# First two tiles of the second expert layer built from the tokens of seven experts, in a fused attention and two-layer MoE kernel

## What was changed

The first two tiles (EARLY_TILES = 2) belong to expert 0 and take only tokens of layer 1's first seven turns, whose gating is complete while turn 7 is still being computed. The parts of the change:

- The gating of the 21 columns is cut in pieces, which stand between DVE's `s1_low` (the low parts of the hidden blocks, L1049) and `w_low` instructions of turn 7, from its third hidden block on.
- `rank_early` and `sum_early` on PE and `early_slots` and `early_list` on DVE list expert 0's first 512 tokens among these columns: 2 and 21 small matmuls, and 12 rank operations, three of 96 elements and two of 1536 on DVE.
- The records (gate weights and token numbers) are stored in two parts, 21 columns and 3. POOL fetches tiles 0 and 1 after the first part.
- The rest of the gating, the ranks, the full list (now 68 slots instead of 64, one `tile_val` and `row_hot` for both picks instead of two) and the tables of tiles run in DVE's list between its work for tiles 0 and 1. `rank_all` stands in tile 0's first output half, `sum_slots(0)` after tile 1's first quarter and `sum_slots(1)` after its last.
- `spare` is 512 minus the number of expert 0's early tokens, if that is positive; it is added to expert 0's count, so that slots which the early tiles leave empty are counted.
- Tile 1 uses the weights of tile 0 as they are (`turn_of`), without splitting them once more. `turn_x2(2)` stands between tile 1's output halves.

```diff
-    TILES = 2 * N // TILE + E
+    EARLY_TILES = 2
+    TILES = 2 * N // TILE + E + 2
...
+        def turn_of(j):
+            return E if isinstance(j, int) else E + j - 1
...
-            fetch(0)
-            fetch(1)
+            for par in range(EARLY_TILES):
+                fetch(par, LATE * P)
+            pool.wait_ge(out_zeroed, 16)
+            pool.wait_ge(y_ready, TPE * E)
...
+            def last_step(j):
+                hidden(j, FT - 2)
+                combine(j, 0, 4)
+                hidden(j, FT - 1)
+                combine(j, 4, 6)
+                rank_early()
+                combine(j, 6, 14)
+                turn_y(j, 0)
+                combine(j, 14, 17)
+                sum_early()
+                gate_y(j, 0, None)
+                turn_y(j, 1)
+                combine(j, 17, 20)
+                gate_y(j, 1, None)
+                combine(j, 20, 24)
+                turn_y(j, 2)
+                turn_x2(0, 0, 0)
+                gate_y(j, 2, None)
...
+            x_low(0)
+            meta_early(0)
+            w_low(E, CH, 1)
+            w_low(E, CH + 1, 1)
+            meta_early(1)
+            gating_abs(1, BEHIND)
+            gating_ratio(1, BEHIND)
+            h_low(0, 0)
+            w_low(E, CH + 2, 1)
+            gating_noise(1, BEHIND)
+            gating_first(BEHIND)
+            h_low(0, 1)
+            gating_second(BEHIND)
+            gating_owner(BEHIND)
+            w_low(E, CH + 3, 1)
+            h_low(0, 2)
+            records(1, BEHIND)
+            h_low(0, 3)
+            x_low(1)
+            tile_counts()
+            slot_places()
+            hots(0)
+            for t in range(TPE):
+                dve.wait_ge(y_stored[t], 16 * E)
+            dve.wait_ge(w_step, 4)
+            add(0, 0, 0)
+            add(0, 0, 1)
+            tile_tables()
+            h_low(1, 0)
+            dve.wait_ge(token_sums, E + 2)
+            slot_hots(1, SLOTS)
+            h_low(1, 1)
+            row_hots(1, 0)
+            row_hots(1, 1)
+            h_low(1, 2)
+            h_low(1, 3)
+            all_list()
+            for c in range(CH):
+                w_low(E + 1, c, 2)
```

More of the change, by code:

```diff
@@ new lines, in rank_early, with sum_early @@
+            def rank_early():
+                pe.wait_ge(owner_up, 1)
+                nc.tensor.matmul(bank[7][:, 0:COLS], before[:], owner[:, 0, :], start=True, stop=True)
+                nc.tensor.matmul(bank[7][:, COLS:2 * COLS], ones[:], owner[:, 0, :], start=True, stop=True).then_inc(early_ranks, 1)
+            def sum_early():
+                slots = 2 * EARLY_TILES
+                pe.wait_ge(hot_up, E + 2)
+                for c in range(LATE):
+                    last = nc.tensor.matmul(bank[7][:, 2 * COLS:2 * COLS + 2 * slots], rows_by_slot[:, :, c], tile_val[:, :, 0:slots, c],
+                                            start=(c == 0), stop=(c == LATE - 1))
+                last.then_inc(token_sums, 1)
@@ L899, in tile @@
                                                     start=(f == 0 and n == 0), stop=(f == FT - 1 and n == 2))
[L900 removed]
+                            if not first and half == 0 and f == 0 and n == 0:
                                 last.then_inc(part_used[CH - 1], 1)
[L902 removed]
+                        if not first and half == 1 and f % 2 == 1 and f < FT - 1:
                             last.then_inc(part_used[CH + f // 2], 1)
                     last.then_inc(o_ready, 1)
[L906 to L907 removed]
+                    if second and half == 0:
+                        turn_x2(j + 1, 1 - par, pair_no + par)
+            for par in range(EARLY_TILES):
+                tile(par, par, True, 0)
+            tiles(pe, tile)
         @block.vector
@@ L1107, in gating, with gating_ratio @@
                 V.tensor_tensor(z_abs[:, cols, :], z_abs[:, cols, :], z, ALU.max).then_inc(z_up, 1)
+            def gating_ratio(part, cols):
+                one = hot[:, cols, :]
                 dve.wait_ge(exp_up, part + 1)
@@ L1208, in step @@
                             xg_low(k, 1)
-                    if k is None and wk is not None and s == 2:
-                        gating(0, slice(0, LATE))
                     if wk is not None and s in (3, 4, 5):
@@ L1368, in x_low @@
+            s1_low(E - 1, 7)
+            w_low(E - 1, CH + 3, 1)
+            records(0, BEFORE)
+            early_slots()
+            w_low(E, 0, 1)
+            early_list()
+            for c in range(1, CH):
+                w_low(E, c, 1)
             def x_low(j):
@@ new lines, in _ @@
+            dve.wait_ge(token_sums, E + 2)
[8 more added lines that the diff above has]
+                w_low(E + 1, c, 2)
+            dve.wait_ge(tiles_ready, 1)
+            x_low(2)
+            meta(2, 0, 1)
+            add(1, 1, 0)
+            for c in range(CH, 2 * CH - 1):
+                w_low(E + 1, c, 2)
+            add(1, 1, 1)
@@ L1427, in _ @@
+            w_low(E + 1, 2 * CH - 1, 2)
+            tiles(dve, tile)
         @block.scalar
```

384 lines of the change are left out of this document (229 added, 155 removed).

## The program it belongs to

```
# layer 1: every (token, expert) logit in descending order; an expert takes at most 384 tokens
for idx in order:
    tok, e = idx // E, idx % E
    if assigned[tok] >= 0 or counts[e] >= cap: continue
    assigned[tok] = e; counts[e] += 1
out[mask_e] = relu(x[mask_e] @ w1[e]) @ w2[e]
# layer 2: two experts for each token, weighted
noisy_logits = x @ w_gate + log1p(exp(x @ w_noise)) * noise
top2 = argpartition(-noisy_logits, 2, axis=1)[:, :2]
top2_w = softmax of the two noisy logits
out[mask] += top2_w[mask, k, None] * (relu(x[mask] @ w1[e]) @ w2[e])
```

## The kernel as it stood

| | us |
|---|---|
| median of 3 runs | 1404.2 |
| the runs | 1394.73, 1404.2, 1405.46 |
| profiled execution, device time | 1394.59 |
| its span in the trace | 1392.8 |
| outside the span | 1.8 |
| mean granted PE clock | 0.94 of full |

### Profiler output for the unedited kernel

One profiled execution on the slowest core, in us unless ns is written; L12 is line 12 of the kernel. 1 busy time (PEld: TensorE's weight loads), 2 busy tenths in 40 slices (PEclk: granted clock), 3 DMA queues, 4 the chain that ended last, 5 costly groups with the idle time before them and its releaser, 6 DMA issues.

```text
span 1392.8 us, 27991 instructions
## 1 busy us (share of the span) xinstructions
PE 1253.8 (90%) x9673; PEld 1109.4 (80%) x9673; DVE 935.0 (67%) x1917; ACT 581.9 (42%) x1240; POOL 287.3 (21%) x336
## 2 busy tenths in 40 slices
PE   7999972399899999888749999999999999999997
PEld 6888861388687787787629898989999999999996
DVE  4777756788887787553775666666666666676762
ACT  4666641123332232332314454545454545454541
POOL 3000000201202202201022242423333333232322
PEclk9999985599999999998959999999999999999999
DMA  8888854134244232523111523325151522425210
GB/s 139 169 166 168 160 172 141 64 129 130 70 136 128 69 128 92 180 68 129 54 43 57 173 76 106 106 61 175 35 192 60 193 59 77 151 68 174 75 49 20
DMA packets 174284, 154.66 MB, mean 111 GB/s; under 512 B 105102, under 2 KB 137870, under 8 KB 174225
## 3 DMA queue, kind: packets, MB, share of 16 engines
q1 hardware_dynamic: 151552, 102.83, 27.0%
q0 software_dynamic: 16128, 44.56, 10.4%
q10 hardware_dynamic: 6544, 6.49, 1.3%
HBM read 210.32 MB, written 33.75 MB: 175 GB/s over the span
## 4 chain that ended last, share of the span: by engine, by line
issue 36%; PE 34%; DVE 11%; POOL 9%; DMA 6%; ACT 2%; POOLq 1%; DVEq 0%; ACTq 0%
PE bank L739 6%; PE bank L759 6%; DMA out<-result,token_now 3%; PE bank L621 3%; DMA xg<-x_dram,token_of 3%; POOL partial L407 3%; POOL out L411 3%; PE bank L630 2%; PE bank L609 2%; PE bank L881 2%; POOL held L389 2%; PE bank L691 2%; PE bank L645 2%; PE bank L898 1%; POOL x L393 1%
## 5 line engine op out<-in xcount | busy, mean ns | idle before, releaser
L545 DVE TENSOR_TENSOR w_part<-w_sb,w_part 128x1024 fp32r<-128x1024 f32 x288 | 351.3, 1223 | 107.9 <-ACT w_part L539 99.8
L539 ACT CAST w_part<-w_sb 128x1024 fp32r<-128x1024 f32 x288 | 298.3, 1045 | 209.5 <-PE bank L898 163.7
L881 PEld LDWEIGHTS bank<-x2T,w_part 128*128 128x128 f32 x2688 | 328.5, 193 | 3.9 <-DVE x2T L1372 1.8
L881 PE MATMUL bank<-x2T,w_part 128*128 128x256 f32 x2688 | 329.3, 284 | 1.4 <-DVE x2T L1372 1.4
L898 PE MATMUL bank<-w_part,h2T 128*128 128x512 f32 x1344 | 312.1, 391 | 0.0
L898 PEld LDWEIGHTS bank<-w_part,h2T 128*128 128x128 f32 x1344 | 250.2, 188 | 50.8
L759 PE MATMUL bank<-w_part,hT 128*128 128x512 f32 x576 | 156.7, 411 | 8.1 <-DVE w_part L545 8.1
L739 PE MATMUL bank<-xgT,w_part 128*128 128x384 f32 x768 | 147.4, 347 | 2.1 <-DVE hT L1049 1.4
L365 POOL DMA_INDIRECT xg<-x_dram,token_of x24 | 32.6, 1358 | 554.7 <-DVE token_of L1080 305.1
L739 PEld LDWEIGHTS bank<-xgT,w_part 128*128 128x128 f32 x768 | 136.8, 194 | 4.5 <-DVE xgT L1045 1.4
L1602 ACT ACTIVATE h2T<-bank 128x512 fp32r<-128x512 f32 x112 | 66.9, 597 | 170.1 <-PE bank L881 170.1
(11 more groups left out here) (260 smaller groups left out, 1341.9 us busy)
## 6 DMA issues: line engine op xcount, KB each, us to landing
w_sb<-in_moe_w SPq DMA_DIRECT2D x288, 512.0 KB
k_in<-in_k SPq DMA_DIRECT2D x32, 240.0 KB
v_in<-in_v SPq DMA_DIRECT2D x32, 240.0 KB
q_in<-in_q SPq DMA_DIRECT2D x32, 192.0 KB
x_dram<-x_sb SPq DMA_DIRECT2D x32, 192.0 KB, 3.3
out<-zeros SPq DMA_DIRECT2D x1, 6144.0 KB, 19.7
y_dram<-y_sb ACTq DMA_DIRECT2D x24, 256.0 KB, 2.1
x<-y_dram,slot_now POOLq DMA_INDIRECT x56, 3.7
```

The costliest lines, as they stand in the source:

```text
L539: scalar.copy(split_part(0, c), raw_part(c)).then_inc(hi_ready[c], 1)
L545: nc.vector.tensor_tensor(split_part(1, c), raw_part(c), split_part(0, c).bitcast(F32), ALU.subtract).then_inc(lo_ready[c], 1)
L881: last = nc.tensor.matmul(bank[2 + g % 2][:, at:at + TILE], w1_part[a][:, kt, f * P:(f + 1) * P], x2T[b][:, kt, :], start=(f % 2 == 0 and ...
```

## On the chip

The kernel now needs 1.4% less time.

| | before | changed |
|---|---|---|
| median, first comparison | 1400.51 us (1394.73 to 1405.46) | 1377.85 us (1374.62 to 1380.47) |
| ratio, 95% interval | | 0.986 [0.9818, 0.9902] |
| median, second comparison | 1396.52 us (13 runs, 1391.97 to 1406.63) | 1380.33 us (1375.47 to 1380.81) |
| ratio, 95% interval | | 0.988 [0.9841, 0.9918] |
| span of the first trace | 1392.8 us | 1378.7 us |

A forecast was written before the change was run, and what follows sets the result against it. Between the layers it took DVE's chain, then PE's list, then a fetch as the bound. Tile 2 starting at 754.7 instead of 778.54 gains 23.8 us; off 1399.6 that forecasts 1376 us, range 1364 to 1389.

The forecast's parts named there:

- Step 1: End of layer 1, with gating pieces and early list matmuls added: PE ready for tile 0's transposes at 688.7 us.
- Step 2: Fetch of the early rows: landing between 688.6 and 689.4 us, nearly hidden; tile 0's first quarter at 691.8 for 729.54.
- Step 3: Tile 0 with gating between its low halves: 1.0 us of waiting, 24.6 us in all, to 716.4.
- Step 4: Tile 1 with both list sums and the fetch for tile 2 in it: tile 2 starts at 754.7 us.
- the two lists: Two times 24 list matmuls in tile 1: 3.0 us each, taken to halve at full clock from 5.6.
- wait for tile 2's rows: Behind tile 1's first output half: PE waits 3.8 us for rows landing at 745.8, POOL's issues slowed by `w_low`.
- the clock, counted apart: One fall of PE's clock with its hand-over, for the wait of 3.8 us in tile 1: 2.6 us.
- The sum: Tile 2's start moves from 778.54 to 754.7, a gain of 23.8 us; taken off 1399.6 it forecasts 1376.
- the moved work is dearer than its gap: Rival, chance 0.20: dearer lists, early sums or another clock fall between the layers leave a gain of 15 to 18 us.
- The waits are shorter: Rival, chance 0.13: no clock fall in tile 1 and no port lock at the two fetches, gain 28.6 us, 1371.
- the last two: Rivals, 0.02 each: early tiles of no use, gain 0 to 4 us, 1398; or more tiles in layer 2, 1422.
- What the next profile should show: Signs between the layers and in layer 2: tile 0 near 692, tile 2 near 755, list matmuls about 125 ns.

The follow-up runs named there:

- the packed values: Changed kernel with the list matmuls' moving values laid in one piece, VectorE writing them in strides: 1393.05 us, ratio 0.9975 to the kernel before.
- list after the second quarter: Changed kernel with the first half of the list sums behind tile 1's second quarter instead of its first: 1379.32 us, ratio 0.9917 to the kernel before.

## Review

### Why the prediction was right, and where it was not

- **Step 1, the end of layer 1.** Right to 1.6 us: PE was ready at 690.27 for 688.7. Of that 0.8 us lies ahead of turn 7, and another 0.8 comes between its first hidden blocks and weight part 6, where the prediction counted 0.35; PE waits 0.95 us for that part, as before, and gives nothing back. `sum_early` takes 70 ns a matmul for 65, which is luck: the 65 were made by halving 233 ns, and those do not halve. `y_sb` stands bare with 0.82 us.
- **Step 2, the early fetch.** Right. One of tile 0's two issues was slowed, to 1.96 us, where the prediction had both near that, and PE never waited for the rows. Tile 0's quarter started at 692.92 for 691.8.
- **Step 3, tile 0.** 24.1 us for 24.6; the wait for `h_low` was 0.2 for 1.0.
- **Step 4, tile 1, failed**: 47.45 us where the sum has 38.3.

| term of step 4 | predicted | measured |
|---|---|---|
| first quarter | 2.9 | 3.03 |
| wait for row_hot | 2.6 | 2.11 |
| the two lists | 6.0 | 11.3 |
| three quarters | 8.65 | 10.95 |
| output halves and transposes | 11.8 | 15.0 |
| wait for tile 2's rows | 3.8 | 5.04 |
| the clock, counted apart | 2.6 | in the rows above |

The lists are 5.3 us over. The failed step is the sentence that takes 3.0 for them "as the hidden matmuls and the transposes both halve": an operand that is read with a stride doesn't halve with the clock, as the packed values show. The clock cost 5.5 us instead of 2.6: three falls for one counted, and the one at the second list is a consequence of its stride; 1.3 of the 5.5 us lie ahead of the wait for the rows and only shorten it. The wait for the rows is 1.2 us over, and in that term two errors partly cancel: the loads delay the rows by 3 us, which step 4 doesn't have, and the slower PE reaches its transposes later.
- **The sum.** The gain in the trace is 14.1 us for 23.8. The 9.8 missing are tile 1's 9.15 and tile 0's later start (1.1), less its shorter run (0.5). That the median met the forecast is in good part luck. In the first comparison the medians lie 22.7 us apart, close to the 23.8, but the kernel before has four runs there, from 1394.73 to 1405.46. Over 13 runs it has 1396.52, and the changed kernel is 16.2 us faster. The prediction took its gain off 1399.6, the middle of three runs: some 3 us too much at the start and some 8 too much gain partly cancel, and leave a median of 1380.33, 4 us above 1376.
- **The rivals.** The price was that of "the moved work is dearer than its gap": lists at 233 ns and more falls of the clock, a gain of 15 to 18, where the trace has 14.1 and the second comparison 16.2. It had 0.20. The argument against it, that its rows were taken at half clock, was the wrong one. "The waits are shorter" did not happen: both the falls of the clock and the slowed issues were there. Nor did the last two.
- **What the next profile should show**: the start near 692, no stretch over 4 us without PE between the layers, the wait of 2 to 3 us for `row_hot` and 23.29 us a tile came true. The lists at about 125 ns, the wait of 1 us for `h_low` in tile 0 (0.2), a wait of at most 4 us for the rows, and tile 2 before 762 did not; by its own rule, tile 2 at 764.48 makes the forecast of the gain wrong, though not the range.
- **Open**: why execution and execution of one kernel differ by 5 us ahead of tile 0, inside layer 1, was not looked into.

### What to carry to other kernels

Before a small matmul is moved to where TensorE is the bound, look at how its operands lie before you halve a duration that was read at the low clock: with the moving operand strided it stayed at 235 ns, and with only the stationary one strided it fell from 113 to 70. A transfer that was alone before the move may meet another that the move releases; look for who frees the buffers of the next loads. Two corrections can be worth more together than alone, where each leaves a fall of the clock that the other removes. And a correction that makes the next queue's work late gives back much of what it wins: 6.3 us at tile 2 became 2.2 at tile 3.

### What the runs showed of the hardware

- A bf16 matmul of 136 columns whose values lie 48 bytes apart takes 235 ns at 1.2 and at 2.4 GHz; in one piece 113 and 70 ns, with the stationary operand still strided. With 8 columns and a stationary operand with that stride a matmul takes 70 ns at 2.4 GHz, and with it in one piece 28 ns at 1.2 GHz.
- VectorE writes bf16 in steps of 256 to 272 bytes at 2.4 ns an element (`tensor_scalar`) and 4.5 (`tensor_tensor`), against 0.4 and 0.6 in one piece. A broadcast in the innermost dimension takes the same operation from 1.01 to 1.86 us. The Trainium skill ("Advanced Engine Details and Errata", section "2x-1p Requirements") asks for a unit step in the innermost dimension for the faster mode; the run agrees.
- The granted clock fell to 1.2 GHz at 743 us, in the second list of strided matmuls, after 21 us in which TensorE was never idle, and in "list after the second quarter" at the end of the first list after 26 us; with the list in one piece it stayed at 2.4 GHz in the second list.
- A gather of 128 rows by POOL lands 2.3 to 2.7 us after its issue without weight loads beside it, and 5.5 to 6.0 us beside weight loads.
